# Attention scores of a head pair from two halves of the partitions, with unpadded q

### What is the reference?

```python
def _attn_ref(q, k, v):
    scores = scale * np.matmul(q, k.transpose(0, 1, 3, 2))
    mask_plain = (rel >= 0) & (rel < window)                                   # window 32
    mask_dil = (rel >= 0) & (rel < window * dilation) & (rel % dilation == 0)  # dilation 4
    masks = np.stack([mask_plain if h < H // 2 else mask_dil for h in range(H)], axis=0)
    scores = np.where(masks[None], scores, -1000000000.0)
    attn = np.exp(scores - np.max(scores, axis=-1, keepdims=True))
    attn = attn / (np.sum(attn, axis=-1, keepdims=True) + 1e-09)
    return np.matmul(attn, v)
...
def reference(**kwargs):
    attn_out = _attn_ref(**attn_kwargs)
    x = attn_out.transpose(0, 2, 1, 3).reshape(B * S, H * D)
    x = _moe_ref(x=x, **moe_kwargs)     # top 2 of 8 experts, 512 -> 1024 -> 512
    return _moe2_ref(x=x, **moe2_kwargs)  # (silu(x @ w_gate) * (x @ w_val)) @ w_out, 512 -> 1536 -> 512
```

### What was edited?

q is no longer padded: it is held as the 128 partitions on which two heads lie above each other, and comes in one transfer a tile instead of two. The scores of one head come from a product over its own 64 partitions of q and k, and the two heads of a pair follow each other, into two PSUM banks; both groups of a tile are made ahead of the turning of the probabilities, and wait for both masked groups of the tile before. The zero fill of q and its semaphore are gone. k and q of the first tile are issued ahead of the masks. The zero rows are stored behind the last logits transfer and not in the loop, for 7 blocks (36 to 42) and not 9.

```diff
--- before.py
+++ after.py
@@ -46,6 +46,7 @@
 DC = D // P
 TT = N // P
 MT = (2 * N + E * (P - 1)) // P
+FULL = 2 * N // P
 ROW = 16 + D + 16
 EW = (D * F + F * D) // P
 CH = 1024
@@ -145,7 +146,7 @@
 
 
 
-        q_sb = [part(HEADS * QT).rearrange("p (s a i) -> p s a i", s=2, a=PAIRS) for _ in range(2)]
+        q_sb = [part(PAIRS * QT).rearrange("p (a i) -> p a i", a=PAIRS) for _ in range(2)]
         k_sb = [part(PAIRS * P).rearrange("p (a i) -> p a i", a=PAIRS) for _ in range(2)]
         v_sb = [part(HEADS * VW).rearrange("p (h d) -> p h d", h=HEADS) for _ in range(2)]
         probs = [part(HEADS * P, QT).rearrange("p (s k) -> p s k", s=HEADS) for _ in range(2)]
@@ -217,7 +218,6 @@
         r_const = sem("r_const")
         qk_in = [sem(f"qk_in{i}") for i in range(2)]
         v_in = [sem(f"v_in{i}") for i in range(2)]
-        q_zero = sem("q_zero")
         z_made = sem("z_made")
         z_out = sem("z_out")
         scores = sem("scores")
@@ -318,23 +318,19 @@
                 sp.dma_start(k_sb[u], kt[bass.ds(t, 1)].rearrange("o p (a i) -> p (o a) i", a=PAIRS)).then_inc(qk_in[u], 16)
 
             def load_q(t, u):
-                for s in range(2):
-                    rows = slice(HEAD * s, HEAD * (s + 1))
-                    sp.dma_start(q_sb[u][rows, s], qt[bass.ds(t, 1), rows].rearrange("o p (a i) -> p (o a) i", a=PAIRS)).then_inc(qk_in[u], 16)
+                sp.dma_start(q_sb[u], qt[bass.ds(t, 1)].rearrange("o p (a i) -> p (o a) i", a=PAIRS)).then_inc(qk_in[u], 16)
 
             def load_v(t, u):
                 sp.dma_start(v_sb[u], vt[bass.ds(t, 1)].rearrange("o p (h d) -> p (o h) d", h=HEADS)).then_inc(v_in[u], 16)
 
+            load_k(0, 0)
+            load_q(0, 0)
             sp.dma_start(masks, cm).then_inc(mask_in, 16)
-            load_k(0, 0)
-            sp.wait_ge(q_zero, 1)
-            load_q(0, 0)
             sp.dma_start(cfs[:], cf).then_inc(const_in, 16)
             sp.dma_start(wgate[:], wgn).then_inc(const_in, 16)
             load_v(0, 0)
             sp.dma_start(cbf[:], cb).then_inc(r_const, 16)
             load_k(1, 1)
-            sp.wait_ge(q_zero, 2)
             load_q(1, 1)
             sp.dma_start(noise_sb, noise).then_inc(r_const, 16)
             sp.dma_start(crs, cr).then_inc(r_const, 16)
@@ -345,11 +341,6 @@
                     sp.wait_ge(scores, 2 * t + 2)
                     load_k(t + 2, u)
                     load_q(t + 2, u)
-                if not isinstance(t, int) and u == 0:
-
-
-                    sp.wait_ge(z_made, 1)
-                    sp.dma_start(ysort[bass.ds((j + (MT + 1 - TILES // 2)) * P, P), :], zeros).then_inc(z_out, 16)
                 if exists(t - 3):
                     sp.wait_ge(l_copied, t - 2)
                     x_t = x_sb[c]
@@ -384,6 +375,9 @@
             for c in range(XB):
                 sp.wait_ge(x_out[c], 48 * (TILES // XB))
             load_logits(slice(early_tt, TT))
+            sp.wait_ge(z_made, 1)
+            for i in range(FULL, MT):
+                sp.dma_start(ysort[i * P:(i + 1) * P, :], zeros).then_inc(z_out, 16)
 
 
             def put(t, m, u):
@@ -408,17 +402,20 @@
             def step(j, u, j3, c):
                 t = 2 * j + u
                 if exists(t):
-                    pe.wait_ge(qk_in[u], 48 * (j + 1))
+                    pe.wait_ge(qk_in[u], 32 * (j + 1))
                 if isinstance(t, int) and t == 1:
                     pe.wait_ge(const_in, 32)
+                if exists(t):
+                    if after(t):
+                        pe.wait_ge(masked, 2 * t)
+                    for a in range(PAIRS):
+                        for s in range(2):
+                            rows = slice(HEAD * s, HEAD * (s + 1))
+                            mm = pe.matmul(ps_s[s][0:QT, a * P:(a + 1) * P], q_sb[u][rows, a, :], k_sb[u][rows, a, :],
+                                           start=True, stop=True)
+                            if a == PAIRS - 1:
+                                mm.then_inc(scores, 1)
                 for s in range(2):
-                    if exists(t):
-                        if after(t):
-                            pe.wait_ge(masked, 2 * t - 1 + s)
-                        for a in range(PAIRS):
-                            mm = pe.matmul(ps_s[s][0:QT, a * P:(a + 1) * P], q_sb[u][:, s, a, :], k_sb[u][:, a, :],
-                                           start=True, stop=True)
-                        mm.then_inc(scores, 1)
                     if exists(t - 1):
                         pe.wait_ge(expd, 2 * t - 1 + s)
                         if exists(t - 2):
@@ -663,9 +660,6 @@
                         o[:, :, :, 0:HEAD], rinv[:].unsqueeze(3).to_broadcast([QT, 2, PAIRS, HEAD]),
                         ALU.mult).then_inc(normed, 1)
 
-            for u in range(2):
-                nc.vector.memset(q_sb[u][HEAD:P, 0], 0.0)
-                nc.vector.memset(q_sb[u][0:HEAD, 1], 0.0).then_inc(q_zero, 1)
             nc.vector.memset(zeros, 0.0).then_inc(z_made, 1)
             nc.vector.memset(cum[:, 1, 0:1], 0.0)
             dve.wait_ge(mask_in, 16)
@@ -911,7 +905,7 @@
                 nc.scalar.copy(hT[:, 0, 4 * half:4 * half + 4, :],
                                wide[0][:, half, :].rearrange("p (c i) -> p c i", c=4)).then_inc(m_hhi, 1)
 
-            act.wait_ge(z_out, 16 * (TILES // 2 - 3))
+            act.wait_ge(z_out, 16 * (MT - FULL))
 
             def store_y(t):
                 act.wait_ge(m_y, t + 2)
@@ -1026,7 +1020,7 @@
                     else:
                         load(n + 2, m + 1, c % 2, wffn[:, (c + 2 - PER) * CH:(c + 3 - PER) * CH])
 
-            pool.wait_ge(qk_in[0], 48)
+            pool.wait_ge(qk_in[0], 32)
             for c in range(2):
                 pool.dma_start(stage[c][:], raw(0, c)).then_inc(w_in[c], 16)
             pool.wait_ge(const_in, 32)
```

### What does the profiler show before the change?

One profiled execution on the slowest core, in us unless ns is written; L12 is line 12 of the kernel. 1 busy time (PEld: TensorE's weight loads), 2 busy tenths in 40 slices (PEclk: granted clock), 3 DMA queues, 4 the chain that ended last, 5 costly groups with the idle time before them and its releaser, 6 DMA issues.

```text
span 1202.9 us, 19407 instructions
## 1 busy us (share of the span) xinstructions
PE 1139.0 (95%) x6316; PEld 1002.6 (83%) x6317; DVE 412.6 (34%) x703; ACT 293.3 (24%) x675; POOL 483.7 (40%) x335
## 2 busy tenths in 40 slices
PE   7999439997899999999999998999999999999998
PEld 7999437886688888888888887999999999999997
DVE  6677452222122222222222224342232333323322
ACT  5777401121111111111112112221121121211211
POOL 5883054458483838392967517710010010100000
PEclk9999669999899999999999999999999999999999
DMA  8998338884242424332333322301020020200000
GB/s 251 285 314 274 64 111 280 271 261 131 70 142 81 135 79 126 100 124 94 131 122 121 106 79 77 98 27 53 1 79 0 0 78 0 78 0 0 27 1 27
DMA packets 62637, 129.26 MB, mean 107 GB/s; under 512 B 12784, under 2 KB 20976, under 8 KB 62608
## 3 DMA queue, kind: packets, MB, share of 16 engines
q0 software_dynamic: 18128, 64.42, 18.2%
q1 hardware_dynamic: 32240, 42.17, 10.8%
q10 hardware_dynamic: 12240, 22.29, 5.4%
HBM read 94.21 MB, written 34.64 MB: 107 GB/s over the span
## 4 chain that ended last, share of the span: by engine, by line
PE 80%; DMA 8%; POOL 4%; issue 3%; SPq 2%; DVE 2%; ACT 1%; POOLq 0%; ACTq 0%; DVEq 0%
PE bank L483 11%; PE bank L485 11%; PE bank L484 10%; PE bank L587 4%; PE bank L589 4%; PE bank L588 4%; PE wide L587 4%; PE wide L589 4%; PE wide L588 4%; PE bank L419 3%; PE wide L605 3%; DMA rest<-xrows,ids 3%; PE wide L606 3%; PE wide L607 3%; DMA xsort<-rest 3%
## 5 line engine op out<-in xcount | busy, mean ns | idle before, releaser
L1007 POOL TENSOR_TENSOR wts<-stage,cfs 128x1024 fp32r<-128x1024 f32 x82 | 156.1, 1904 | 129.7 <-PE bank L485 119.6
L1009 POOL TENSOR_TENSOR wts<-stage,wts 128x1024 fp32r<-128x1024 f32 x82 | 196.6, 2398 | 6.4
L483 PE MATMUL bank<-wts,xin 128*128 x344 | 141.7, 412 | 13.7 <-POOL wts L1009 10.5
L779 DVE TENSOR_TENSOR hid<-wide,hid 128x512 fp32r<-128x512 f32 x86 | 59.5, 691 | 266.9 <-ACT hid L911 254.1
L483 PE MATMUL bank<-wts,hid 128*128 x344 | 140.3, 408 | 0.3 <-ACT rest L920 0.3
L911 ACT CAST hid<-wide 128x512 fp32r<-128x512 f32 x86 | 50.5, 587 | 363.7 <-PE wide L534 323.0
L485 PE MATMUL bank<-wts,xin 128*128 x344 | 137.8, 401 | 0.0
L484 PE MATMUL bank<-wts,xin 128*128 x344 | 137.8, 401 | 0.0
L485 PE MATMUL bank<-wts,hid 128*128 x344 | 136.6, 397 | 0.0
L484 PE MATMUL bank<-wts,hid 128*128 x344 | 135.8, 395 | 0.0
L1084 POOL DMA_INDIRECT rest<-ysort,posi x36 | 34.4, 955 | 249.8 <-PE bank L570 240.1
(11 more groups left out here) (126 smaller groups left out, 1935.9 us busy)
## 6 DMA issues: line engine op xcount, KB each, us to landing
stage<-wexp POOLq DMA_DIRECT2D x64, 512.0 KB, 4.0
xsort<-rest SPq DMA_DIRECT2D x43, 256.0 KB
ysort<-rest ACTq DMA_DIRECT2D x43, 256.0 KB
rest<-xsort ACTq DMA_DIRECT2D x42, 256.0 KB
stage<-wffn POOLq DMA_DIRECT2D x18, 512.0 KB, 3.8
arena<-vt SPq DMA_DIRECT2D x24, 260.0 KB, 4.1
arena<-kt SPq DMA_DIRECT2D x24, 256.0 KB, 3.8
arena<-qt SPq DMA_DIRECT2D x48, 96.0 KB, 4.3
```

What stands on the lines that cost most here:

```text
L483: pe.matmul(dst, lhs[:, 0, c, :], w_hi_at, start=first, stop=False)
L779: nc.vector.tensor_tensor(hT[:, 1, cs, :], wide[0][:, half, :].rearrange("p (c i) -> p c i", c=4), hT[:, 0, cs, :].bitcast(F32), ALU.subtr ...
L1007: nc.gpsimd.tensor_tensor(hi, stage[u][:], cvec(K_ONE, 1).to_broadcast([P, CH]), ALU.mult).then_inc(w_hi, 1)
L1009: nc.gpsimd.tensor_tensor(lo, stage[u][:], hi.bitcast(F32), ALU.subtract).then_inc(w_lo, 1)
```

### How long did it take before?

| | before |
|---|---|
| median of 3 runs | 1205.48 us (1201.16 to 1205.67) |
| span of the profiled execution | 1202.9 us |
| PE busy | 1139.0 us (95%) |
| PEld busy | 1002.6 us (83%) |
| DVE busy | 412.6 us (34%) |
| ACT busy | 293.3 us (24%) |
| POOL busy | 483.7 us (40%) |
| DMA moved | 129.26 MB, mean 107 GB/s |
| q transfers | 48 of 96.0 KB |

### What did the forecast say?

PE was taken to bound each attention tile, with ACT and DMA close behind. The shorter tile gives 10 us, the start about 1, remaining q waits are paid by fewer zero rows: net minus 11, 1194.5 us, range 1187 to 1204.

### Faster or slower?

Faster: a run takes 1.0% less time than it did.

| | before | after |
|---|---|---|
| median | 1205.49 us (4 runs, 1201.16 to 1205.67) | 1193.05 us (4 runs, 1190.81 to 1194.88) |
| ratio | | 0.9895 [0.9866, 0.9925] |
| span of the profiled execution | 1202.9 us | 1192.2 us |
| first router sum on DVE (attention is over) | 141.9 us | 129.2 us |
| first gather of the expert blocks | 165.2 us | 152.6 us |

The kernel is 12.4 us (1.0%) faster. The last four lines are start times in the two traces: attention ends 12.7 us sooner, and 10.7 us of that are left when the feed-forward layer begins.

A forecast was written before the change was run, and what follows sets the result against it.

The forecast's parts named there:

- the one forecast: Attention scores on PE: a head pair's products overlap on two row halves; fully overlapped, groups shrink from 1.82 to about 0.91 us.
- The step of the tile: Attention, each tile: from 4.79 to 4.3 to 4.4 us, so 24 tiles give 24 x 0.43 = 10 us.
- only a part of the overlap would count: Attention tile: PE could need 3.9 us, but ACT's 3.86 us, its handshakes and near-limit DMA come next.
- The waits for q: Attention: faster PE asks DMA for tiles sooner, so some waits stay or are added; one before was 1.32 us.
- fewer zero rows pay for them: Attention DMA: zero-row blocks of 256 KB leave the crowded stage, offsetting the waits for q that stay or are added.
- The start: Kernel start: not waiting for the zero fill and the masks gives about 1 us more.
- all that follows shifts: Stages behind attention: all hang on its end and shift with it.
- The strongest way to the other side: Attention up to 95 us: DMA starves PE, some six half-clock drops at 2 us, no overlap; 1214 us; slower 0.06.

### Why was the prediction right?

The forecast was 1194.5 us in a range of 1187 to 1204, 11 us less than before; 1193.05 us were measured, 12.4 us less, ratio 0.9895 [0.9866, 0.9925].

**The main cause is the one forecast: the products of the two heads of a pair run beside each other on the two halves of PE's rows.** The 16 score instructions of a tile took 1.05 us and not 1.82, and in the trace they start in twos, 6 or 7 ns apart. With q padded again, with its zero fill and its two transfers, and the new order kept, they took 1.82 us again, a tile 0.62 us more than in the changed kernel, and the kernel 1208.28 us, which is the time of the kernel before (1207.1 us beside it). Over 21 tiles that is 13.0 us, where the two times are 15.2 us apart; its tile 2 also began 2.5 us later. Its two transfers made no wait behind the first two tiles. The Trainium skill, "TensorE: Matmul & The Clock Gate", section "Why this matters for your kernels", states that small-K products whose operands lie in distinct row groups run concurrently, and that a small-K product alone takes the time of a full one. The runs agree with both: 1.05 us in turn against 1.82 padded, and at half speed 3.90 against 3.73 us, with the same 213 ns from one instruction to the next, when neighbours lie on the same half.

**The step of the tile was read right and a little large.** Forecast were 4.3 to 4.4 us a tile and 10 us in all; it became 4.44, which is 0.35 us less and 7.4 us over 21 tiles. The prediction held that only a part of the overlap would count, because of ScalarE's busy time and its handshakes. The handshakes are the answer. Of the 0.77 us that the scores became shorter, 0.27 us go into a wait for ScalarE: in the changed kernel the second half of the turning waits for the second exponentials. With ScalarE's copies of the logits moved behind these, the turning was free (0.81 and not 1.08 us), but the products with v then waited for ScalarE's copy of what was turned; the tile stayed at 4.45 us and the time, 1191.45 us, was not distinguishable. The padded kernel in the new order waits at the same copy, and its tile is 0.27 us longer than before the change (5.06 against 4.79): with both score groups ahead of the turning, PE has less other work while ScalarE copies. Another 0.15 us a tile are lost in the turning behind the half-row products (0.81 us without a wait, against 0.66 behind the padded ones). The Trainium skill, "TensorEngine Tiling (Array Packing)", key properties, says that changing the tiling mode drains the engine; the 0.15 us would fit that, but no run separates it.

**The waits for q were forecast as staying; they went away, and that was the larger miss.** Between tiles 2 and 23 waits and the slow tiles behind them had cost 4.9 us, and the changed kernel has none. The prediction held the DMA's load against the faster PE. The load stayed (0.95 busy), but the waits went with the second q transfer of each tile: with two again the kernel took 1198.44 us, 0.9952 [0.9927, 0.9977] of the kernel before, with a wait of 0.93 us that left PE slow for the next group. That is about 5 us by the times, of which the trace shows about 3 as waits and what follows them. Putting the nine zero-row stores back into the loop cost 2.8 us between tiles 3 and 23 of its trace, with two waits for v, but the time was 1193.57 us, no difference. So "fewer zero rows pay for them" isn't borne out in the total.

**The start was forecast at 1 us gained and cost 2.05 us.** The first scores do begin 3.85 us sooner, but then PE waits 7.49 us for the second tile's q, which arrives at 13.58 us, and tile 2 begins at 18.75 and not 16.70 us. GpSimd, which waits for the same first q, now starts two loads of 512 KB 3.85 us sooner, beside the second tile's loads. That these delay it is argued from the trace; the start was not put back by itself.

**Two terms were missing and nearly cancel.** From the start of the last tile to the router it took 17.3 and not 19.7 us: in the kernel before, the granted clock fell to half at 130.0 us, 7.8 us behind the start of that tile, and in the changed kernel 11.2 us behind it, so that more of the last products ran at full speed. And the stage behind attention took back part: from first to last gather 97.4 us against 94.5. In all eight traces this stretch took 92.4 to 98.4 us, whatever the edit; why, stays open. The prediction's "all that follows shifts" was right to within these 2 to 3 us.

**That the total came so close is partly luck.** The forecast was 10 us by the tile, 1 us by the start and nothing by the waits. The traces have 7.4 us by the tile, 2.05 us lost at the start and 4.9 us by waits that are gone.

**The strongest way to the other side did not come.** It was a half-speed PE after frequent DMA waits, at 1214 us (six drops at 2 us each on 1205.5 us would be 1217.5; the missing 3.5 us have no term). A half-speed PE was in fact the danger, and a much larger one, but not through waits. With the very same products, grouped by head instead of in turn, PE stayed at half speed through all of attention and the kernel took 1290.95 us.

### What carries over to other kernels?

Two products over 64 partitions pay when they alternate between the halves of PE's rows and write to different PSUM banks: 1.82 became 1.05 us for eight. (Whether the banks must differ was not tried by itself.) Alternate them one by one, and look at the durations of products that you did not touch (here 2.51 against 1.35 us) to see whether PE reached its full speed. Before groups are moved together, ask which copy on another engine the work between them was hiding; and where DMA is near full, try fewer transfers of the same bytes: one q transfer a tile and not two was worth about 5 us here, and leaving nine zero-row stores of 256 KB out of the loop nothing that the time shows.

### What did the runs show of the hardware?

PE can be busy without a gap (40.00 of 40 us, and so for some 190 us) and stay at half speed. With float32 score products on 64 partitions, four or more in a row on the same half, the tiles took 8.74 and 9.9 us, against 4.44 us when neighbours alternated between the halves. The views print a granted clock of 1.00 there, because the trace's list of clock levels begins only with the first rise to full speed: at 259.9 and 288.6 us in these two runs, in the experts, just where the durations of the products halve. With alternating halves that rise came at 17.3 us, and in three other runs at 21.2 to 22.6; with padded q, in the kernel before, it came at 13.95 us. Why products in a row on one half keep the clock down was not tried.

Two products on different halves start 6 or 7 ns apart; on one half, and over all 128 rows, an instruction of this size starts 213 ns behind the one ahead of it at half speed. That explains why 16 instructions took 2.92 us with the heads one behind the other and 3.90 us split by the turning: in the first case the second head's products began on the other half while the first head's were still running, and in the second the turning stood between them.
